# Attention with ten bias tiles of their keys' width in place of four of 576 columns

## The diff under test

The number of bias tiles, and of the row extremes that go with them, becomes 2 * NT = 10: one for each block of rows and head of a pair, as wide as that block's keys. `BIASES` is also the count by which `exp_done` starts, so GpSimd may begin a tile when the exponential of ten tiles earlier is done, where it was four. The tiles of blocks 3 and 4 lie where the four lay, and the other six behind the last of attention's other tiles. The sums at the start use the tiles of block 4 for their scratch.

```diff
-BIASES = 4
+BIASES = 2 * NT
...
-            bias = [sb(f"bias{i}", [P, S], F32, a) for i in range(BIASES)]
-            s16, s_pos = bias[0][0:BH, :], bias[1][0:BH, :]
+            wide_bias = {n: sb(f"bias{n}", [P, KEYS[n // 2]], F32, a) for n in range(2 * 3, BIASES)}
+            s16, s_pos = (wide_bias[n][0:BH, :] for n in (2 * NT - 2, 2 * NT - 1))
             neg_max = [sb(f"neg_max{i}", [P, 1], F32, a) for i in range(BIASES)]
...
             e_most = sb("e_most", [P, 1], F32, a)
+            bias = [sb(f"bias{n}", [P, KEYS[n // 2]], F32, a) for n in range(2 * 3)] + [wide_bias[n] for n in range(2 * 3, BIASES)]
```

## The computation

```python
scores = scale * np.matmul(q, k.transpose(0, 1, 3, 2))      # batch 2, heads 8, seq 576, head_dim 64
cum = np.cumsum(np.maximum(s, 0.0), axis=-1)
bias = -(cum[:, :, :, None] - cum[:, :, None, :])
scores = np.where(causal, -1000000000.0, scores + np.minimum(bias, 0.0))
attn = np.exp(scores - np.max(scores, axis=-1, keepdims=True))
attn = attn / (np.sum(attn, axis=-1, keepdims=True) + 1e-09)
x = np.matmul(attn, v)          # then laid out as 1152 tokens of 512
# mixture 1: each token's best of 8 experts, relu(x @ w1[e]) @ w2[e], times the gate
# mixture 2: the sum over 4 experts of p[:, e] * (relu(x @ w1[e]) @ w2[e])
```

## Where the time went without the edit

| | |
|---|---|
| median of 3 runs | 690.85 us (688.33 to 690.99) |
| the profiled execution | 690.1 us, its span 688.2 us |
| TensorE matmul busy | 660.5 us (96%) |
| VectorE busy | 461.6 us (67%) |
| ScalarE busy | 302.0 us (44%) |
| GpSimd busy | 288.3 us (42%) |
| bias tiles on GpSimd (L571), 80 | 63.5 us busy, 29.6 us idle before them, 24.3 us of it put down to the exponentials (L712) |
| add and row extreme on VectorE (L952), 80 | 37.0 us busy, 20.8 us idle before them |
| bias tiles' share of the chain that ended last | 3% |

### One profiled run, no edit

How to read it: one execution, slowest core, us unless ns; L and a number is a source line. 1 busy time by engine, 2 the same in 40 slices (tenths; PEclk the granted TensorE clock), 3 DMA queues, 4 the chain that set the end, 5 groups by cost and what they waited for, 6 DMA issues and landing times.

```text
span 688.2 us, 12717 instructions
## 1 busy us (share of the span) xinstructions
PE 660.5 (96%) x4576; PEld 595.3 (87%) x4577; DVE 461.6 (67%) x1091; ACT 302.0 (44%) x704; POOL 288.3 (42%) x273
## 2 busy tenths in 40 slices
PE   5899999779999999999999999999999999999996
PEld 4677777669999999999889989988998899899885
DVE  4688888837888888759466556656654765566463
ACT  2778887336778766625133133313322331333120
POOL 4688778162222222134241453155225424531515
PEclk9899999899999999999999999999999999999999
DMA  6635506258787676611010110011012102110003
GB/s 206 236 111 182 182 23 204 100 168 266 239 259 250 227 235 224 207 62 31 30 39 24 62 62 31 31 62 62 25 37 62 36 27 62 61 31 1 1 0 139
DMA packets 30090, 73.98 MB, mean 107 GB/s; under 512 B 5584, under 2 KB 5584, under 8 KB 30032
## 3 DMA queue, kind: packets, MB, share of 16 engines
q1 hardware_dynamic: 28128, 66.84, 29.7%
q0 software_dynamic: 1584, 5.15, 2.1%
q10 hardware_dynamic: 320, 1.22, 0.6%
HBM read 65.64 MB, written 7.55 MB: 106 GB/s over the span
## 4 chain that ended last, share of the span: by engine, by line
PE 80%; DVE 4%; POOL 4%; issue 4%; DMA 3%; ACT 2%; SPq 0%; DVEq 0%; POOLq 0%; ACTq 0%
PE wide L1570 27%; PE bank L1540 16%; PE bank L1419 7%; PE wide L1540 6%; PE wide L1433 6%; PE bank L1421 3%; PE wide L1435 3%; POOL bias L571 3%; PE bank L1494 2%; DMA stages<-in_moe_w 2%; PE bank L1356 2%; PE bank L1340 2%; PE wide L1308 1%; PE wide L1494 1%; ACT probs L712 1%
## 5 line engine op out<-in xcount | busy, mean ns | idle before, releaser
L1260 DVE SCALAR_TENSOR_TENSOR acc<-wide,p,acc 128x512 f32<-128x512 f32 x135 | 101.3, 750 | 72.6 <-PE wide L1570 72.6
L571 POOL TENSOR_TENSOR bias<-cum_bc,cum_col 64x64 f32<-64x64 f32 (+4 forms) x80 | 63.5, 802 | 29.6 <-ACT probs L712 24.3
L640 POOL TENSOR_TENSOR wr1l<-stages,wr1h 128x1024 fp32r<-128x1024 f32 x8 | 19.2, 2403 | 103.4 <-ACT wr1h L789 103.4
L640 POOL TENSOR_TENSOR wr0l<-stages,wr0h 128x1024 fp32r<-128x1024 f32 x7 | 16.8, 2404 | 101.3 <-ACT wr0h L789 101.3
L1570 PE MATMUL wide<-wr0h,hT0l 128*128 128x512 f32 x144 | 56.1, 389 | 0.0
L1570 PE MATMUL wide<-wr0h,hT0h 128*128 128x512 f32 x144 | 56.1, 389 | 0.0
L1570 PE MATMUL wide<-wr1h,hT1h 128*128 128x512 f32 x144 | 56.1, 389 | 0.0
L1570 PE MATMUL wide<-wr1h,hT1l 128*128 128x512 f32 x144 | 56.0, 389 | 0.0
L1570 PE MATMUL wide<-wr0l,hT0h 128*128 128x512 f32 x144 | 56.0, 389 | 0.0
L1570 PE MATMUL wide<-wr1l,hT1h 128*128 128x512 f32 x144 | 56.0, 389 | 0.0
L952 DVE CUSTOM_DVE_ANT_0 bias<-wide,bias 64x64 f32<-64x64 f32 (+4 forms) x80 | 37.0, 485 | 20.8 <-PE wide L1313 13.1
(11 more groups left out here) (304 smaller groups left out, 2112.5 us busy)
## 6 DMA issues: line engine op xcount, KB each, us to landing
stages<-in_moe_w SPq DMA_DIRECT2D x96, 512.0 KB, 4.3
cum_bc<-cum_dram SPq DMA_DIRECT2D x6, 576.0 KB, 8.2
x_rows<-x_slots SPq DMA_DIRECT2D x7, 384.0 KB, 4.5
v_nat<-in_v SPq DMA_DIRECT2D x8, 320.0 KB, 3.0
q_raw<-in_q SPq DMA_DIRECT2D x8, 288.0 KB, 4.1
k_raw<-in_k SPq DMA_DIRECT2D x8, 288.0 KB, 4.8
cum_bc<-cum_dram ACTq DMA_DIRECT2D x2, 576.0 KB, 4.7
x_dram<-x_nat SPq DMA_DIRECT2D x1, 1024.0 KB, 5.8
```

The costliest lines, as they stand in the source:

```text
L571: g.tensor_tensor(bias[u % BIASES][0:R, 0:K], cum_bc[0:R, bass.ds((4 * odd + 2 * pl + hh) * S, K)], cum_col[0:R, i, bass.ds(it * 4 + (2 * ...
L640: g.tensor_tensor(wr[r % 2][1][:, W2AT:ROUND_W], stage[slot], wr[r % 2][0][:, W2AT:ROUND_W].bitcast(F32), ALU.subtract).then_inc(m["w2_lo" ...
L1260: ins = ve.scalar_tensor_tensor(out=acc[:, t, :], in0=y, scalar=p_, in1=acc[:, t, :], op0=ALU.mult, op1=ALU.add)
```

## A guess before measuring

Attention was taken to be paced by TensorE, with VectorE and ScalarE chained closely. A gain of 2.4 us at most, likeliest about 0.7 us, with nothing behind attention changing but its start, gave 690.2 us, between 687.0 and 692.8 us.

## Timing with the edit

New time over old: 1.0179, so slower.

The changed kernel takes 702.53 us in the median of 4 runs (701.6 to 705.38), against 690.92 us for the kernel before (688.33 to 691.72, 4 runs): 1.0179 of its time, with a 95% interval of 1.0155 to 1.0204. It is slower by about 11.6 us. The profiled execution took 701.6 us, its span 699.7 us.

What follows compares the result with a forecast made beforehand.

Steps and rivals of the forecast that it cites:

- GpSimd's freed wait: Attention: GpSimd's wait for exponentials that free a tile, 13.9 us in the 69 us shown, 2.8 us a pair, is removed.
- VectorE's idle time put down to the bias: Attention: 5.4 us of VectorE's idle time blamed on GpSimd; the prediction held most of it to be waits for scores.
- GpSimd's wait would move to its first weight split of each pair: Attention: GpSimd runs ahead to the first 448-wide tile, then waits for the ScalarE copy that the first split needs.
- The last three tiles: End of each pair's bias tiles: delivered at most 0.3 us sooner; 2.4 us at most over eight pairs, likeliest about 0.7.
- the term against it: VectorE's small operations in attention: 0.2 us more in each of 40 units, half on the path, giving about 695 us.
- its way to a slower kernel: Attention: GpSimd's closer packed bias tiles hold up VectorE's small operations, as the 128x2 addition of 0.65 us; chance of slower 0.07.
- the half "on the path": Attention: half of the 0.2 us added in each of 40 units was taken to lengthen the kernel.

Runs made afterwards that it cites:

- the kernel with the early pause: The changed kernel with one pause a pair, before the third tile of GpSimd's run (the first 192-wide one): 690.0 us, ratio 0.999.

## Review

### Why the prediction was wrong

The prediction was 690.2 us, within 687.0 to 692.8, with 0.81 for no change. Measured were 702.53 us. The main cause of the 11.6 us (1.0179 of the time before): with ten tiles GpSimd writes seven bias tiles back to back at each turn from one pair of heads to the next (3.72 us), and VectorE's small addition of 1e-9 to the row sums, 128x2 numbers and 0.16 us by itself, stands still until the last of them is written, up to 2.93 us. VectorE's work for the next block waits behind it. Shown by: the same kernel without the addition takes 689.95 us; with the addition made as two instructions of one column, 690.08 us; with a pause of 0.24 us between the tiles, 690.0 us.

- **GpSimd's freed wait is worth little, and VectorE's idle time put down to the bias was for scores.** Right. Where the addition is left out of both kernels, ten tiles and four take 689.95 and 689.77 us: the freedom brings nothing. Right too was that GpSimd's wait would move to its first weight split of each pair (the computing of a weight's low part, which needs a copy by ScalarE). It grew to 42.1 us in attention, and of this 29.7 us remain in the kernel without the addition, at no cost.
- **The last three tiles come at most 0.3 us sooner, so at most 2.4 us can be won.** A bound that held, but the 0.3 us were no slack. The prediction took them from the time between the end of ScalarE's copy (61.96 us) and the split (62.26 us). In the changed kernel the split also starts 0.3 us behind the copy (51.28 and 51.57 us), though GpSimd has been idle for 5.30 us, and it does so at all eight pairs. So the split doesn't begin sooner after the copy, and there was no gain.
- **The step that failed is the size of the term against it.** The prediction named the right mechanism as its way to a slower kernel, closer packed tiles that hold up VectorE's small operations, and even the right instruction, which had taken 0.65 us. But it priced the holds at 0.2 us more in each of 40 units, half of that on the path, and so came to 695 us with a chance of 0.07; its own sum of 690.2 us has nothing for them. In the kernel before, no hold had gone past one GpSimd instruction (at most 1.10 us). In the changed kernel a hold went on over up to four boundaries between tiles. All 40 additions together took 20.0 us above 0.155 us each, 9.1 us before: 0.27 us more per unit, not far from the 0.2 us. But they were not spread over 40 units: seven of them, one at each turn, took 1.86 to 2.93 us, and ScalarE and TensorE idled behind one of them for 1.97 and 1.62 us. Two turns in a row lie 15.4 us apart, 13.7 us before; over seven turns that makes 11.9 us, the measured loss within its error.
- **Why the half "on the path" was wrong as well.** Without the addition the kernel before took 0.9986 of its time (0.9972 to 1.0001), so that its 9.1 us of short holds were almost wholly off the path: the engines' overlap hides 0.5 us in each of several units, but not 2.5 us in one. The cost is not a share of the sum of the holds: with GpSimd allowed six tiles ahead the sum was 18.9 us, and the loss about 6 us. It goes with the longest ones. Allowed 4, 6, 8 and 10 tiles ahead, the longest additions took 1.10, 2.04, 2.92 and 2.93 us, and the kernel took 690.8, 696.7, 701.9 and 702.5 us.
- **What the rows could have told.** GpSimd's order after the change could be read off the program: seven tiles whose exponentials are long done, between the last split of one pair and the first of the next, with nothing to wait for. The prediction did lay out that GpSimd would run ahead up to the first 448-wide tile, for what this gives; it did not ask what a run without a pause does to the engine beside it. That a hold would outlast several tiles stood in no row of the kernel before.

The Trainium skill, "SBUF — State Buffer", section "Who interferes with whom", says that VectorE and GpSimd share one pair of SBUF ports, taken as an exclusive lock, by a VectorE instruction in a two-port mode or with two inputs in SBUF. By "VectorE: DVE Perf Modes", section "Mode 2×_2P", a float32 tensor-scalar from SBUF to SBUF can enter such a mode if its outermost dimension longer than one is even, or odd and the same in source and destination. The trace agrees for both forms (2.93 us for tensor-scalar on 128x2, 2.92 us for tensor-tensor with two inputs). It agrees too for what lies outside the rule: the addition over 128x1, which has no such dimension, took 0.146 us at most, and the reciprocal 0.155 us at most in the kernel without the addition. The first page, section "Summary: rules for kernel authors", also says that the second to come is blocked "until the first finishes". Here the runs differ, and they decide: the addition was held past the ends of up to four GpSimd instructions. That the ports are what holds it is the page's account; the runs show only which forms are held.

One thing stays open: when VectorE is let in between two GpSimd instructions that follow without a pause. Between two bias tiles it was let in at all seven turns of the kernel before, at none of the 22 such boundaries that its standing additions met in the changed kernel, and again at seven of seven with one pause ahead of the third tile of the run. Between a bias tile and a weight split, or the other way round, it was let in in every kernel, unless it had come less than 0.05 us before. One reading fits both the changed kernel and the kernel before: VectorE is held where the next tiles were already queued, their waits passed, when it came, and let in where they were not. But one addition of the kernel with the early pause (69.03 us) and one of the kernel with a pause ahead of the seventh tile (115.97 us) were let in between two tiles with two and three more queued, and so were those at splits. With GpSimd allowed six tiles ahead, a last tile that it was free to start only after VectorE had come went first as well. No run told these apart.

### What to carry to other kernels

More buffers for an engine off the critical path are not free: they let it run in an unbroken burst, and where that engine is GpSimd, a tiny VectorE instruction can stand until the burst ends. Before giving GpSimd room, look on VectorE for short SBUF-to-SBUF instructions of the forms that were held here (a tensor-scalar over two columns, two SBUF inputs), compare the longest of each line with its shortest, and see what hangs behind it; such a loss stands in busy time and in no list of waits. The mends are small: a form of the instruction that isn't held (here one column at a time), or a short pause in GpSimd's run, placed early: ahead of the third or the fifth of the seven tiles it gave 690.0 and 690.65 us, ahead of the seventh 696.24 us.

### What the runs showed of the hardware that was not expected

- A VectorE instruction of 0.16 us was held for 2.93 us by GpSimd instructions of 0.50 to 0.93 us each, past four of their ends. With a pause of 0.24 us ahead of each of them it took 0.16 us at six of seven turns, and 0.41 us at the other.
- The same addition over one column was never held: 80 of them took 0.131 to 0.146 us, the run of 3.71 us going on beside them.
- A pause that ended before VectorE's instruction came also freed it (0.49 us in place of 2.93 at that turn). Why stays open: there GpSimd had not yet passed the waits of its next tiles, but at another turn it had, and the instruction took 0.16 us.
- Seven bias tiles took 3.71 to 3.73 us at every turn, with VectorE held beside them or not: GpSimd lost nothing by it. Where VectorE's instruction was there first, GpSimd's seems to wait: the 576-wide tile that started in the midst of VectorE's computing of k's low part (two SBUF inputs, 1.01 us from 64.18 us) took 1.66 us in the kernel before, the other one of the pair 1.14 us. No run varied this.
